# Attention and two expert layers: another order of VectorE's, ScalarE's and GpSimd's work within an attention tile

### What does this kernel compute?

```python
def _attn_ref(q, kv, w_sr):
    kv_pool = kv.reshape(B, H // r, r, W // r, r, C).mean(axis=(2, 4))
    k = v = kv_pool.reshape(B, -1, C) @ w_sr
    s = scale * (q @ k.transpose(0, 2, 1))
    a = np.exp(s - s.max(-1, keepdims=True))
    a /= a.sum(-1, keepdims=True) + 1e-09
    return (a @ v).astype(np.float32)
...
def _moe_ref(x, w_gate, w1, w2):
    logits = x @ w_gate
    expert_idx = np.argmax(logits, axis=1)
    ...
    for e in range(E):
        mask = expert_idx == e
        h = np.maximum(x[mask] @ w1[e], 0.0)
        out[mask] = gate_w[mask, None] * (h @ w2[e])
```

### Which lines change?

Within a tile's body, VectorE's, ScalarE's and GpSimd's work is put in another order. Each weight chunk's size goes into a column of its own, and one reduction over the columns behind the loop takes the place of the running maximum. ScalarE makes the high part of a weight chunk from the unscaled chunk with the scale in the activation, before GpSimd scales the chunk in place. TensorE's and SyncE's programs are untouched.

```diff
@@ -142,7 +142,7 @@
         def sem(name):
             return ctx.enter_context(nc.semaphore(f"{name}{layer}"))
 
-        self.size, self.largest = sb("weight_size", [P, 2]), sb("weight_largest", [P, 2])
+        self.size, self.largest = sb("weight_size", [P, 2, E]), sb("weight_largest", [P, 2])
         self.over_all, self.floor = sb("weight_over_all", [P, 2]), sb("weight_floor", [P, 2])
         self.loaded = [sem(f"sizes_loaded{w}_") for w in range(2)]
         self.sized, self.grown = sem("weights_sized"), sem("largest_grown")
@@ -154,24 +154,17 @@
     def wait_sized(self, eng, e, w):
         eng.wait_ge(self.sized, e * 2 + (w + 1))
 
-    def vec_clear(self, dve):
-        self.nc.vector.memset(self.largest[:], 0.0).then_inc(self.grown, 1)
-        self.nc.vector.memset(self.size[:], 0.0).then_inc(self.grown, 1)
-
     def vec_size(self, dve, e, w):
         dve.wait_ge(self.loaded[w], e * 16 + 16)
-        dve.wait_ge(self.grown, e * 2 + (w + 1))
-        self.nc.vector.tensor_reduce(self.size[:, w:w + 1], self.chunks[w], AX.X, ALU.max,
+        self.nc.vector.tensor_reduce(self.size[:, w, bass.ds(e, 1)], self.chunks[w], AX.X, ALU.max,
                                      apply_absolute_value=True).then_inc(self.sized, 1)
 
-    def vec_grow(self, dve, e, w):
-        dve.wait_ge(self.sized, e * 2 + (w + 1))
-        dve.wait_ge(self.grown, e * 2 + (w + 2))
-        self.nc.vector.tensor_tensor(self.largest[:, w:w + 1], self.largest[:, w:w + 1], self.size[:, w:w + 1],
-                                     ALU.max).then_inc(self.grown, 1)
+    def vec_largest(self, dve):
+        dve.wait_ge(self.sized, 2 * E)
+        self.nc.vector.tensor_reduce(self.largest[:], self.size[:], AX.X, ALU.max).then_inc(self.grown, 1)
 
     def pool_reduce(self, pool):
-        pool.wait_ge(self.grown, 2 * E + 2)
+        pool.wait_ge(self.grown, 1)
         self.nc.gpsimd.partition_all_reduce(self.over_all[:], self.largest[:], P,
                                             bass.bass_isa.ReduceOp.max).then_inc(self.reduced, 1)
 
@@ -241,19 +234,16 @@
         self.nc.scalar.activation(self.parts[:, :, 0, :], self.raw(w).rearrange("p (b c) -> p b c", c=P), ACT.Copy,
                                   scale=self.k.wscale[:, self.layer, w:w + 1]).then_inc(self.high, 1)
 
+    def wait_turn(self, eng, e, w):
+        eng.wait_ge(self.turns, e * 2 + (w + 1))
+
     def pool_scale(self, pool, e, w):
-        pool.wait_ge(self.loaded[w], e * 16 + 16)
+        pool.wait_ge(self.high, e * 2 + (w + 1))
         scale = self.k.wscale[:, self.layer, w:w + 1].to_broadcast([P, FF])
         self.nc.gpsimd.tensor_tensor(self.raw(w), self.raw(w), scale, ALU.mult).then_inc(self.scaled, 1)
 
-    def act_high_scaled(self, act, e, w):
-        act.wait_ge(self.scaled, e * 2 + (w + 1))
-        act.wait_ge(self.turns, e * 2 + (w + 1))
-        self.nc.scalar.activation(self.parts[:, :, 0, :], self.raw(w).rearrange("p (b c) -> p b c", c=P),
-                                  ACT.Copy).then_inc(self.high, 1)
-
     def pool_low(self, pool, e, w):
-        pool.wait_ge(self.high, e * 2 + (w + 1))
+        pool.wait_ge(self.scaled, e * 2 + (w + 1))
         self.nc.gpsimd.tensor_tensor(self.parts[:, :, 1, :], self.raw(w).rearrange("p (b c) -> p b c", c=P),
                                      self.parts[:, :, 0, :], ALU.subtract).then_inc(self.low, 1)
 
@@ -1096,25 +1086,43 @@
                                      ACT.Copy).then_inc(router.copied, 1)
 
             def body(t, par, g, b, e):
-                for kb in range(KB):
-                    if kb == 0 and has(t, 3):
-                        copy(t - 3, 1, 1 - par, g - 3 + par)
-                    if kb == 3 and has(t, 2):
-                        copy(t - 2, 0, par, g - 2)
+                def turned(kb):
                     if has(t, 1):
                         high_x(t - 1, 1 - par, kb)
-                    if kb == 0 and has(t, -1):
-                        high_q(t + 1, 1 - par)
+
+                def row(i):
+                    if routes(g - 2):
+                        router.act_row(act, g - 2, par * QS + i)
+
+                def weigh(s):
                     if has(t, 0):
-                        for s in range(QS):
-                            if done_at[s] == kb:
-                                exps(t, par, s)
-                    if kb in (1, 2, 4, 5) and routes(g - 2):
-                        router.act_row(act, g - 2, par * QS + (1, 2, 4, 5).index(kb))
-                    if kb == 4 and par == 0 and routes(g - 2):
-                        router.act_exps(act, g - 2)
-                    if kb == 3 and b == 1 and e is not None:
-                        split.act_high_scaled(act, e, par)
+                        exps(t, par, s)
+
+                turned(0)
+                if has(t, -1):
+                    high_q(t + 1, 1 - par)
+                turned(1)
+                weigh(0)
+                if b == 1 and e is not None:
+                    split.wait_turn(act, e, par)
+                    split.act_high(act, e, par)
+                turned(2)
+                weigh(1)
+                if par == 0 and routes(g - 2):
+                    router.act_exps(act, g - 2)
+                row(0)
+                turned(3)
+                row(1)
+                if has(t, 2):
+                    copy(t - 2, 0, par, g - 2)
+                row(2)
+                turned(4)
+                weigh(2)
+                row(3)
+                if has(t, 2):
+                    copy(t - 2, 1, par, g - 2)
+                weigh(3)
+                turned(5)
                 if isinstance(t, int) and t == 1:
                     scales.act_high(act)
 
@@ -1154,31 +1162,38 @@
                     scales.vec_maxima(dve)
                 if isinstance(t, int) and t == 1:
                     scales.vec_scales(dve)
-                for kb in range(KB):
-                    if has(t, 0):
-                        for s in range(QS):
-                            if done_at[s] == kb:
-                                maxima(t, par, s)
-                    if kb == 0:
-                        route(("denominator", "row_floor"), ("own", "exp_sum"))
-                    if kb == KB - 1:
-                        route(("ranks", "advance"), ())
+                def low(kb):
                     if has(t, 1):
                         low_x(t - 1, 1 - par, kb)
-                    if kb == 0:
-                        route(("unit", "power"), ("slot", "exp_eps"))
-                        if has(t, -1):
-                            low_q(t + 1, 1 - par)
-                        route(("logits", "scale"), ("gate", "slot_0"))
-                    if kb == 3:
-                        route(("best", "gaps", "ranked", "winner", "hot"), ("slot_1",))
-                    if kb == 3 and e is not None:
-                        sizes[b].vec_size(dve, e, par)
-                        if e is not None:
-                            sizes[b].vec_grow(dve, e, par)
+
+                def largest(s):
+                    if has(t, 0):
+                        maxima(t, par, s)
+
+                route(("denominator", "unit", "logits", "best", "gaps"),
+                      ("own", "exp_sum", "slot", "exp_eps", "slot_0", "gate"))
+                low(0)
+                largest(0)
+                if has(t, -1):
+                    low_q(t + 1, 1 - par)
+                low(1)
+                largest(1)
+                route(("row_floor", "ranked", "power", "winner", "scale", "hot"), ())
+                low(2)
+                route((), ("slot_1",))
+                if e is not None:
+                    sizes[b].vec_size(dve, e, par)
+                largest(2)
+                low(3)
+                largest(3)
+                route(("ranks", "advance"), ())
+                low(4)
+                low(5)
                 if isinstance(t, int) and t == 1:
                     scales.vec_low(dve)
                 for layer, end in enumerate((loop0 + 2 * E, loop1 + 2 * E)):
+                    if isinstance(t, int) and t == end:
+                        sizes[layer].vec_largest(dve)
                     if isinstance(t, int) and t == end + 3:
                         sizes[layer].vec_scales(dve, 0)
                         sizes[layer].vec_scales(dve, 1)
@@ -1188,8 +1203,6 @@
 
             nc.vector.memset(router.hot_padded[:], 0.0).then_inc(hot_cleared, 1)
             dve.wait_ge(hot_cleared, 1)
-            for layer in range(2):
-                sizes[layer].vec_clear(dve)
             low_q(0, 0)
             pipeline(dve, body)
             router.slotting.wait(dve, groups - 1)
@@ -1207,31 +1220,23 @@
                             pool.wait_ge(exped, t * QS + i)
                         router.pool_send(pool, u, (1 - par) * QS + i, k.region[0])
 
-                def weights(i):
-
-                    if e is None or b == 0:
-                        return
-                    if par == 0 and i == 0:
```

(21 more changed lines are left out.)

### Where does the old version spend its time?

How to read it: one execution, slowest core, us unless ns; L and a number is a source line. 1 busy time by engine, 2 the same in 40 slices (tenths; PEclk the granted TensorE clock), 3 DMA queues, 4 the chain that set the end, 5 groups by cost and what they waited for, 6 DMA issues and landing times. The chain is left out here.

```text
span 2047.6 us, 64727 instructions
## 1 busy us (share of the span) xinstructions
PE 1849.6 (90%) x18609; PEld 1628.0 (80%) x18610; DVE 1427.5 (70%) x3579; ACT 1243.3 (61%) x2919; POOL 791.9 (39%) x1110
## 2 busy tenths in 40 slices
PE   4789888898888895799999999999499999999998
PEld 3677777787677785688888888888399999999997
DVE  6567777777777775577777777777466666666666
ACT  1266666676666674467777766666255555555554
POOL 0002233334555544144544445554433333333333
PEclk9699999999999998899999999999699999999999
DMA  9502222113444411123333321111111111111110
GB/s 212 134 22 63 76 66 79 60 41 100 135 147 128 137 56 45 49 68 103 96 105 104 104 59 47 45 45 33 45 49 47 49 49 46 43 50 46 48 50 27
DMA packets 131608, 148.94 MB, mean 73 GB/s; under 512 B 33070, under 2 KB 102842, under 8 KB 131520
## 3 DMA queue, kind: packets, MB, share of 16 engines
q1 hardware_dynamic: 90944, 87.57, 16.2%
q0 software_dynamic: 19328, 38.19, 5.8%
q10 hardware_dynamic: 21248, 22.04, 3.6%
HBM read 90.41 MB, written 42.39 MB: 65 GB/s over the span
## 5 line engine op out<-in xcount | busy, mean ns | idle before, releaser
L2008 DVE SCALAR_TENSOR_TENSOR hT_l<-ps_hidden,hT_l 128x512 f16<-128x512 f32 x412 | 283.0, 689 | 183.6 <-ACT hT_l L1965 160.5
L1714 DVE SCALAR_TENSOR_TENSOR hT_l<-ps_hidden,hT_l 128x512 f16<-128x512 f32 x412 | 282.6, 686 | 137.2 <-ACT hT_l L1660 126.2
L1965 ACT ACTIVATE hT_l<-ps_hidden 128x512 f16<-128x512 f32 x412 | 240.2, 597 | 225.9 <-PE ps_hidden L1907 224.8
L1660 ACT ACTIVATE hT_l<-ps_hidden 128x512 f16<-128x512 f32 x412 | 245.5, 596 | 177.4 <-PE ps_hidden L1593 119.3
L2047 POOL DMA_INDIRECT out<-out_rows_l,out_slots_l x206 | 200.5, 973 | 380.1 <-DVE out_rows_l L2016 340.9
L1003 PE MATMUL ps_scores<-K,qT 128*128 128x512 f32 (+1 forms) x1152 | 281.5, 368 | 72.6 <-ACT exps L1083 70.2
L1907 PE MATMUL ps_hidden<-xT_l,W 128*128 128x256 f16 x2472 | 339.0, 274 | 1.0 <-DVE xT_l L1994 1.0
L1593 PE MATMUL ps_hidden<-xT_l,W 128*128 128x256 f16 x2472 | 338.9, 274 | 1.1 <-DVE xT_l L1709 1.1
L1607 PE MATMUL ps_y<-W,hT_l 128*128 x1648 | 307.3, 279 | 9.1 <-DVE hT_l L1714 9.0
L1138 DVE TENSOR_TENSOR expsT<-ps_turn,expsT 128x512 f16<-128x512 f32 x288 | 198.4, 689 | 153.2 <-ACT expsT L1078 142.1
L1921 PE MATMUL ps_y<-W,hT_l 128*128 x1648 | 293.8, 273 | 0.6 <-DVE hT_l L2008 0.6
(11 more groups left out here) (209 smaller groups left out, 2912.0 us busy)
## 6 DMA issues: line engine op xcount, KB each, us to landing
x_l<-rows SPq DMA_DIRECT2D x206, 130.0 KB, 2.1
w_chunk<-in_moe_w SPq DMA_DIRECT2D x32, 512.0 KB
kv_raw<-in_kv SPq DMA_DIRECT2D x16, 768.0 KB, 11.2
q<-in_q SPq DMA_DIRECT2D x48, 256.0 KB
size_chunk<-in_moe_w SPq DMA_DIRECT2D x16, 512.0 KB, 3.7
W<-weight_parts SPq DMA_DIRECT2D x16, 512.0 KB
w_chunk<-in_moe_w ACTq DMA_DIRECT2D x16, 512.0 KB, 3.8
W<-weight_parts ACTq DMA_DIRECT2D x16, 512.0 KB, 3.0
```

The lines of the kernel that those rows point to most:

```text
L1660: nc.scalar.activation(hT[:, p, 0, :], psH[:, (HP * h + p) % HB, :], ACT.Relu).then_inc(h_high, 1)
L1714: nc.vector.scalar_tensor_tensor(out=hT[:, p, 1, :], in0=psH[:, (HP * h + p) % HB, :], scalar=0.0, in1=hT[:, p, 0, :], op0=ALU.max, op1=AL ...
L1965: nc.scalar.activation(hT[:, p, 0, :], psH[:, p, :], ACT.Relu).then_inc(h_high, 1)
L2008: nc.vector.scalar_tensor_tensor(out=hT[:, p, 1, :], in0=psH[:, p, :], scalar=0.0, in1=hT[:, p, 0, :], op0=ALU.max, op1=ALU.subtract).then ...
```

### How long did it take before?

| what | value |
|---|---|
| median of three runs | 2025.4 us (2024.57 to 2033.03) |
| the profiled execution, time / span | 2049.45 us / 2047.6 us |
| TensorE busy over the span | 1849.6 us (90%) |
| VectorE, ScalarE, GpSimd busy | 1427.5, 1243.3, 791.9 us |
| 215 to 330 us (first loop): PE, DVE, ACT busy; clock | 101.10, 86.04, 72.78 of 115 us; 0.97 |
| 430 to 530 us (mostly tiles between the loops) | 92.15, 73.31, 69.06 of 100 us; 1.00 |
| 600 to 700 us (second loop): PE, DVE, ACT busy; clock | 85.28, 73.57, 67.24 of 100 us; 0.97 |
| W<-weight_parts from ScalarE's queue, issue to landing | 3.0 us |

### What was predicted before the run?

The prediction took TensorE as nearly the attention stage's limit, standing still 64.4 us for ScalarE's exponentials. Gains of 18, 28 and 8 us (54) less costs of 14 and 6 left 34: 2025 - 34 = 1991 us, range 1968 to 2020.

### Did it help?

Run time went down by 4.1%.

The kernel went from 2028.3 us (median of four, 2024.57 to 2033.03) to 1945.6 us (median of four, 1942.2 to 1947.78). The ratio is 0.9589 with a 95% interval of 0.956 to 0.9619: 83 us or 4.1% faster. The forecast was 1991 us, with 1968 to 2020 us as its range, so the direction was right and the size was off by a factor of 2.4.

The account below looks back on a forecast made before the run.

Parts of the forecast that it names:

- The mechanism: Attention tiles: VectorE takes the third row maximum late, so TensorE waits for the exponential, 1.75 us in one first-loop tile.
- the clock falling behind the waits: Second loop: behind a 2.76 us wait matmuls run at half speed for a while, four taking 1.65 us, not 0.95.
- The gain in the two loops: First and second attention loops, 16 tiles each: 18 us and 28 us less from an earlier third maximum.
- 20 us of costs: New waits in attention tiles: 14 us from routing steps and 6 us from ScalarE's earlier weight copy, taken off 54 us.
- The gain per tile in the first loop: First attention loop: about 1.1 us less per tile, 18 us over 16 tiles.
- The gain per tile in the second loop: Second attention loop: 1.8 us less per tile with the clock given back, 28 us over 16 tiles.
- The tiles outside the loops: The 16 other attention tiles: 0.5 us less each, 8 us.
- The routing steps in front of the first low part: Six steps before a tile's first low part, which the next turning needs: cost 0.3 us in 48 tiles, 14 us.
- ScalarE's weight copy: Comes earlier, waits for last chunk's placement after GpSimd's 2.12 us subtraction and about 3 us transfer: 0.4 us, 16 tiles, 6 us.
- The forecast's way to a slower kernel: Late placement stops ScalarE 2 us in 16 tiles, routing costs 1 us a tile: 80 against 54, near 2050 us; slower 0.09.

### Why the prediction had the direction and missed the size

The main cause is the place of the weight size in VectorE's queue, with the short running maximum that follows it. Before, this 1.21 us reduction over a weight chunk stood between the fourth low part and the third row maximum of a tile, in 32 of the 48 tiles. The exponential that frees the score buffer for the next tile hangs on that maximum, and TensorE waited for it. With the two moved one step earlier in the kernel before, and nothing else changed, the time went from 2028.5 to 1960.1 us, 68 of the 83 us that the whole change brings. In the kernel after, putting the weight size and the fourth low part in front of that maximum again cost 33.6 us. The rest of the change is worth about 15 us on top. How much of the 68 us is the running maximum's was not tried: its own records add up to 2.6 us in the first loop and 9.3 us in the second, against 19.4 us of the weight size in each.

The mechanism was forecast: the third maximum late, TensorE waiting for the exponential, the clock falling behind the waits. What failed are sizes. The gain in the two loops (the 16 tiles each in which VectorE also sizes weights) was put at 46 us and was 75 us, and 20 us of costs were subtracted that did not come where they were expected. Point by point:

- **The gain per tile in the first loop was sized at 1.1 us and is 2.20 us** (a tile fell from 14.65 to 12.45 us). The forecast leaned on one tile with a wait of 1.75 us and took about 1.1 us of it as removable. TensorE's waits for exponentials in that loop are 26.5 us, 1.66 us a tile on average. They alternate: 2.1 us behind seven of the eight tiles with choosing steps (1.75 us behind the last) and 1.0 to 1.3 us behind the others. They went away whole, and 0.28 us a tile (4.5 us in all) came as a new wait. The forecast also gave the clock back only in the second loop, though the first had 0.96 as well. 18 us were forecast, 35.1 us measured.
- **The gain per tile in the second loop was sized at 1.8 us with the clock, and is 2.48 us**, 39.7 us against 28. TensorE's waits for exponentials there were 35.9 us, 2.2 us a tile, and 0.7 us in all are left.
- **The clock was a term of its own in both loops.** A mean granted clock of 0.964 over 234.3 us and 0.965 over 243.8 us (0.96 and 0.97 in the sums) is a loss of at most 8.4 and 8.5 us, so up to 17 us of the 75 that the loops gained. Before, the clock fell to half at the end of a wait of 2.76 us, for one; with the waits gone it was 1.00 throughout both loops.
- **A wait cost more than its record.** In the first loop, 26.5 us of waits less 4.5 us of new ones, and 8.4 us for the clock, make 30.4 of the 35.1 us. In the tile with the wait of 1.75 us the scores began 2.37 us behind the start of the turned block in front of them (393.68 to 396.05), in the kernel after 0.38 us (365.11 to 365.49). So that wait took 1.99 us, 0.24 us more than its record. For 23 waits that would be 5.5 us, an estimate from one tile, about what is missing.
- **The tiles outside the loops were sized at 0.5 us each, 8 us in all.** Between the loops it was 0.38 us a tile, 12.94 to 12.56 us. From the first to the last score matmul 79.6 us were gained and 74.8 of them in the loops, which leaves 4.8 us for these 16 tiles.
- **The costs, 20 us, were taken off and should not have been.** Of the 49 us that the forecast fell short they are the largest part; the first loop is 17 us and the second 12. The routing steps in front of the first low part were to cost 0.3 us in all 48 tiles; in the two loops they made one wait of TensorE, of 1.8 us, where the first of them was itself held up for 2.22 us. A new wait of about the forecast size does exist, but elsewhere: the turning of the next queries waits for the tile's last low part, which is late since ScalarE makes the last exponential before the last turned block's copy (10 waits and 4.5 us in the first loop, 4.6 us in the second, 0.6 us at the longest). With VectorE's new order and ScalarE's old one it is not there. It stands inside the 12.45 us of a tile. ScalarE's weight copy was to wait 0.4 us in 16 tiles for the placement of the last chunk. The transfer took longer than the 3 us that the forecast used (4.3 us from SyncE's queue, which sends it in this stage; 3.0 us was a time of ScalarE's queue), and the copy did wait, but in 7 of 16 tiles and for 2.6 us in all, and TensorE waited 0.7 us for exponentials in that loop.
- **The forecast's way to a slower kernel did not come.** It needed ScalarE to stand still 2 us for the placement in each of 16 tiles; the longest such wait was 0.89 us.

Why the early move is worth 68 us in the kernel before and the late place 33.6 us in the kernel after: before, the third maximum stood behind the five choosing steps as well, and in the second loop the running maximum behind the size took 0.98 to 1.07 us instead of 0.16 us in 8 of 16 tiles; TensorE waited 1.66 and 2.2 us a tile, and the clock fell. After, with the choosing steps gone from there, the late weight size and low part cost 1.0 us a tile, at full clock. That the choosing steps, the running maximum and the clock make up all of the difference is read from the traces; it wasn't tried singly.

What the rest brought: with VectorE's new order alone, running maximum kept, the kernel took 1955.1 us, so ScalarE's and GpSimd's order with the sizes in columns are worth 9.5 us on top of it. The same parts without VectorE's order made the kernel 16 us slower than before (2044.4 us), since GpSimd's subtraction then fell on VectorE's choosing steps. How the 9.5 us divide between ScalarE's order, GpSimd's order and the columns was not tried.

### What carries over to other kernels?

Look for work that nobody waits for (here a reduction of weights for a later stage) standing in an engine's queue just in front of an operation that frees a buffer of the limiting engine; one place earlier, where that engine was idle anyway (here VectorE stood still 1.39 us before the fourth low part of a tile), it left TensorE waits of at most 0.5 us. Size such a wait from the waits view summed over the whole stage, with the granted clock of the same stage beside it, and not from one tile. Don't subtract feared costs that no row shows on the path of the limiting engine.

### What did the runs show of the hardware that was not expected?

**The clock fell beside waits of 2.1 us and more, though not beside each, and beside pairs of waits of about 2 us; shorter waits left it at 1.00.** The trace of the kernel before around such a wait, in three stretches (columns as above):

```profile
681.00:685.00 4.00, 1.83 (x27) 1.43 (x26) 3.69 (x6) 0.64 (x2) 2.12 (x1) 1.00 0.28 55
685.20:688.40 3.20, 2.81 (x16) 2.41 (x17) 2.12 (x6) 2.74 (x7) 1.36 (x3) 0.50 0.98 319
689.00:692.00 3.00, 3.00 (x30) 2.59 (x29) 2.15 (x7) 1.64 (x3) 0.20 (x1) 1.00 0.36 93
```

TensorE had stood still for 2.76 us up to 685.59, and from 685.20 to 688.40 its clock was at the lower of its two levels, 1.2 GHz: four score matmuls took 1.65 us, not 0.95. Over the first loop of the kernel before, waits of up to 2.1 us went with a mean clock of 0.964. In its two loops together the clock fell beside nine of fifteen waits over 2 us. With the weight size late in the kernel after, the longest waits were 0.8 us and the clock stayed at 1.00. In the first loop of the kernel with VectorE's old order and everything else new they reached 1.7 us, and it stayed at 1.00 as well. In that kernel's second loop two waits of 1.7 to 2.4 us came within 3 us of each other in every other tile, and the mean clock was 0.91. What lies between was not tried.

**A small VectorE operation with two SBUF inputs can last until a long GpSimd operation ends.** In the kernel with VectorE's old order and everything else new, the step that subtracts the best logit took 224 ns at the least and 2923 ns at the most:

```profile
L675 DVE TENSOR_TENSOR att_gaps<-att_lg,att_best x24: 224/225/2923, 162.9 to 821.6; 128x64 f32<-128x64 f32 x24
```

Seven times in the second loop it took 2.56 to 2.92 us, and each time it ended within 0.1 us of GpSimd's 2.14 us subtraction. Before, the running maximum took 0.98 to 1.07 us in 8 of its 16 cases in the second loop, and in all 8 it ended with GpSimd's subtraction; in this one that ran from 681.59 to 683.71:

```profile
682.75 0.98 DVE L170 TENSOR_TENSOR weight_largest<-weight_largest,weight_size 128x1 f32<-128x1 f32 x1
```

The weight size at 681.40, a reduction with one SBUF input, took its usual 1.22 us beside the same subtraction. The Trainium skill says the same, on the page "SBUF — State Buffer", section "Who interferes with whom": a VectorE instruction with two SBUF inputs contends with a GpSimd instruction that reads SBUF, a reduction never does, and whoever issues first gets the ports for the whole instruction. The running maximum agrees with it. The seven cases above agree only in part: by the records VectorE's step started 0.3 to 0.7 us before GpSimd's subtraction, during the DMA issue in front of it, and was held to the subtraction's end all the same.

The kernel after has one such case too, a small VectorE operation on 8 elements that takes a scalar for each partition beside them. It started 0.04 us before GpSimd's subtraction and ended with it, and TensorE's only wait over 1 us in that kernel's second loop came behind it:

```profile
530.90 2.22 DVE L652 TENSOR_SCALAR att_denom<-att_y,v_scale 128x8 f32<-128x8 f32 x1
530.94 2.14 POOL L247 TENSOR_TENSOR weight_parts<-w_chunk,weight_parts 128x1024 f16<-128x1024 f32 x1
...
534.96 0.66 PE L1009 MATMUL ps_turn<-ident,exps 128*128 128x128 f32 x4 [1.83 <-DVE expsT L1146]
```
